# Sharing the turning of h between TensorE and VectorE in the expert tiles of a fused attention, expert and MLP kernel

### What does this kernel compute?

```python
out = np.zeros((N, D), dtype=np.float32)          # N = 4608 tokens, D = 512
for e in range(E):                                # E = 8 experts, F = 1024
    mask = expert_idx == e
    if not mask.any():
        continue
    h = np.maximum(x[mask] @ w1[e], 0.0)
    out[mask] = gate_w[mask, None] * (h @ w2[e])
# before it: x is the output of an attention over packed keys;
# after it: h = out @ w_in; g = h * sigmoid(h); g @ w_out
```

### What was edited?

In tiles 5 to 36 TensorE turns only the first half of h. VectorE takes the second half from bank 1 and writes it turned into bank 4, by 16 transposes of 32 partitions x 128 elements; the relu of that half is done in the split. x is split into two buffers in turn, a tile ahead. VectorE's order becomes: relu of the first half, the 16 transposes, copy of y, split of h, turning and split of x(t+2). In `up`, TensorE fills bank 0 and bank 1 in runs of six matmuls, and waits for VectorE's transposes of the tile before ahead of the first run on bank 1.

```diff
@@ -97,6 +97,7 @@
 T_Y = T_END + 5
 T_ALL = T_Y + NT + 1
 REAL = N // P
+SHARED = range(5, REAL + 1)
 
 
 class Shelf:
@@ -208,6 +209,7 @@
         x_in.append(f.put("x_in1", [P, DM], F32))
         m = bs.behind()
         xT_second = m.put("xT_second", [P, 2, KD, P], F32R)
+        xT_even = m.behind().put("xT_even", [P, 2, KD, P], F32R)
         past_e = m.put("past", [P, NROWT, E], F32)
         ahead = m.put("ahead", [P, NROWT, E + 1], F32)
         back = m.put("back", [P, NROWT], F32)
@@ -310,6 +312,7 @@
         xT_done, xT_hi, xT_lo = sem("xT_done"), sem("xT_hi"), sem("xT_lo")
         up_done, relu_done = sem("up_done"), sem("relu_done")
         up_half, relu_half = sem("up_half"), sem("relu_half")
+        h_turned = sem("h_turned")
         hT_done, hT_hi, hT_lo = sem("hT_done"), sem("hT_hi"), sem("hT_lo")
         down_done = sem("down_done")
         y_kept, y_out = sem("y_kept"), sem("y_out")
@@ -547,6 +550,7 @@
                 if t == NT - 7:
                     load_y(0, 0)
                 elif t == NT - 6:
+                    sp.wait_ge(up_done, SHARED[-1] + 1)
                     load_y(0, 1)
                 elif t == NT - 5:
                     load_y(1, 0)
@@ -882,6 +886,38 @@
                                    c == 0, c == KD - 1)
                 mm.then_inc(up_done, 1)
 
+            def up_shared(t, x, first=False):
+
+                e = expert(t)
+                pe.wait_ge(xT_lo, t + 1)
+                w = weights[:, bass.ds(pe.snap(e & 1), 1), :, :].rearrange("p o a w -> p (o a) w")
+                pe.wait_ge(relu_done, t)
+                for c0 in range(0, KD, 2):
+                    for n in range(2):
+                        if n and c0 == 0 and not first:
+                            pe.wait_ge(h_turned, t - SHARED[0])
+                        for c in range(c0, c0 + 2):
+                            if n == 0:
+                                pe.wait_ge(w_done, NCH * e + c + 1)
+                            lo = c * F + n * 512
+                            mm = three(bank[n], lambda a_: x[:, a_, c, :], lambda b_: w[:, b_, lo:lo + 512],
+                                       c == 0, c == KD - 1)
+                mm.then_inc(up_done, 1)
+
+            def turn_first(t):
+
+                pe.wait_ge(relu_done, t + 1)
+                pe.wait_ge(hT_lo, t)
+                for c in range(KF // 2):
+                    mm = pe.transpose(bank[3][:, c * P:(c + 1) * P], h_sb[:, c * P:(c + 1) * P], ident)
+                mm.then_inc(hT_done, 1)
+
+            def shared(t, x, first=False):
+
+                up_shared(t, x, first)
+                down(t - 1, expert(t - 1), False)
+                turn_first(t)
+
             def turn_h(t):
 
                 pe.wait_ge(relu_done, t + 1)
@@ -980,7 +1016,21 @@
             up_second(expert(1))
             down(0, 0, True)
             turn_h(1)
-            with pe.Fori(2, NT - 2) as t:
+            with pe.Fori(2, SHARED[0]) as t:
+                e, e_last = expert(t), expert(t - 1)
+                up(t, e, False)
+                down(t - 1, e_last, False)
+                turn_h(t)
+            shared(SHARED[0], xT, True)
+            with pe.Fori(SHARED[1] // 2, SHARED[-1] // 2) as r:
+                shared(2 * r, xT_even)
+                shared(2 * r + 1, xT)
+            shared(SHARED[-1], xT_even)
+            t = SHARED[-1] + 1
+            up_shared(t, xT)
+            down(t - 1, expert(t - 1), False)
+            turn_h(t)
+            with pe.Fori(SHARED[-1] + 2, NT - 2) as t:
                 e, e_last = expert(t), expert(t - 1)
                 up(t, e, False)
                 down(t - 1, e_last, False)
@@ -1790,13 +1840,62 @@
             dve.tensor_scalar(h_sb[:, 512:F], bank[1], 0.0, None, ALU.max).then_inc(relu_done, 1)
             split_h(0)
 
-            def tile(t, par):
+            def split_ahead(t, x):
+
+                hi = x[:, 0].rearrange("p c k -> p (c k)")
+                dve.wait_ge(xT_done, t + 1)
+                dve.wait_ge(up_done, t - 1)
+                dve.tensor_copy(hi, bank[2]).then_inc(xT_hi, 1)
+                dve.wait_ge(xT_hi, t + 1)
+                dve.tensor_tensor(x[:, 1].rearrange("p c k -> p (c k)"), bank[2], hi.bitcast(F32),
+                                  ALU.subtract).then_inc(xT_lo, 1)
+
+            def relu_first(t):
+
+                dve.wait_ge(up_done, t + 1)
+                dve.wait_ge(hT_done, t)
+                dve.tensor_scalar(h_sb[:, 0:512], bank[0], 0.0, None, ALU.max).then_inc(relu_done, 1)
+
+            def turn_second(t):
+
+                src = bank[1].rearrange("p (c k) -> p c k", k=P)
+                to = bank[4].rearrange("p (c k) -> p c k", k=P)
+                dve.wait_ge(hT_lo, t)
+                for a_ in range(4):
+                    for b_ in range(4):
+                        i, o = slice(32 * a_, 32 * a_ + 32), slice(32 * b_, 32 * b_ + 32)
+                        turned = dve.transpose(to[o, :, i], src[i, :, o])
+                turned.then_inc(h_turned, 1)
+
+            def split_shared(t):
+
+                dve.wait_ge(hT_done, t + 1)
+                dve.wait_ge(h_turned, t + 1 - SHARED[0])
+                dve.wait_ge(down_done, t + 1)
+                hi, src = hT[:, 0].rearrange("p c k -> p (c k)"), ps[:, 3:5, :].rearrange("p n k -> p (n k)")
+                dve.tensor_scalar(hi, src, 0.0, None, ALU.max).then_inc(hT_hi, 1)
+                dve.wait_ge(hT_hi, t + 1)
+                dve.scalar_tensor_tensor(hT[:, 1].rearrange("p c k -> p (c k)"), src, 0.0, hi.bitcast(F32),
+                                         ALU.max, ALU.subtract).then_inc(hT_lo, 1)
+
+            def tile(t, par, x_turned=False):
 
                 relu_h(t)
-                turn_x(t + 1, par)
+                if not x_turned:
+                    turn_x(t + 1, par)
                 split_x(t + 1)
                 keep_y(t - 1)
                 split_h(t)
+
+            def shared(t, par, last=False):
+
+                relu_first(t)
+                turn_second(t)
+                keep_y(t - 1)
+                split_shared(t)
+                turn_x(t + 2, 1 - par)
+                if not last:
+                    split_ahead(t + 2, xT_even if par else xT)
 
             tile_starts()
             tile(1, 0)
@@ -1806,9 +1905,13 @@
             tile(3, 0)
             tile(4, 1)
             gates_out()
-            with dve.Fori(2, NT // 2 - 3) as r:
+            turn_x(SHARED[0] + 1, 0)
+            split_ahead(SHARED[0] + 1, xT_even)
+            with dve.Fori(2, REAL // 2 - 1) as r:
                 for par in range(2):
-                    tile(2 * r + 1 + par, par)
+                    shared(2 * r + 1 + par, par)
+            shared(SHARED[-1] - 1, 0)
+            shared(SHARED[-1], 1, True)
 
             def split_last(half):
 
@@ -2010,7 +2113,7 @@
                 dve.tensor_tensor(halves(o_sb[2 * par + 1]), halves(bank[q]), cb[:, 0:2, :], ALU.add).then_inc(o_kept, 1)
 
             for t in range(NT - 6, NT - 1):
-                tile(t, 1 - t % 2)
+                tile(t, 1 - t % 2, t == SHARED[-1] + 1)
                 if t in (NT - 5, NT - 4):
                     q = t - NT + 5
                     for j in range(2):
```

### What does the profiler show before the change?

One profiled execution on the slowest core, in us unless ns is written; L12 is line 12 of the kernel. 1 busy time (PEld: TensorE's weight loads), 2 busy tenths in 40 slices (PEclk: granted clock), 3 DMA queues, 4 the chain that ended last, 5 costly groups with the idle time before them and its releaser, 6 DMA issues. The chain is left out here.

```text
span 1412.2 us, 27707 instructions
## 1 busy us (share of the span) xinstructions
PE 1378.3 (98%) x9507; PEld 1243.6 (88%) x9508; DVE 977.2 (69%) x1410; ACT 460.6 (33%) x681; POOL 662.7 (47%) x519
## 2 busy tenths in 40 slices
PE   7999999999999999999999999999999999999998
PEld 4666678878888888887999999999999999999998
DVE  5888555545555555576887777787797778777874
ACT  4887400240001120203333334344453333333331
POOL 2466707797622770507677777776541011101111
PEclk9999999999999999999999999999999999999999
DMA  9994764886733662635545554554674343334330
GB/s 353 364 360 150 249 169 110 240 265 156 211 97 104 201 212 71 152 72 194 149 119 129 141 133 120 141 134 121 226 240 140 118 145 123 136 117 144 123 137 38
DMA packets 296475, 233.22 MB, mean 165 GB/s; under 512 B 173656, under 2 KB 256984, under 8 KB 288864
## 3 DMA queue, kind: packets, MB, share of 16 engines
q1 hardware_dynamic: 261424, 154.88, 37.9%
q10 hardware_dynamic: 26736, 58.65, 12.7%
q0 software_dynamic: 8256, 18.96, 3.6%
HBM read 145.01 MB, written 87.42 MB: 165 GB/s over the span
## 5 line engine op out<-in xcount | busy, mean ns | idle before, releaser
L862 PE MATMUL ps<-wf,xf 128*128 128x256 f32 x3024 | 365.0, 284 | 4.2 <-DVE xf L1941 4.0
L862 PEld LDWEIGHTS ps<-wf,xf 128*128 128x128 f32 x3024 | 364.5, 193 | 4.6 <-ACT cb L1398 4.2
L862 PE MATMUL ps<-xf,wf 128*128 128x256 f32 x2646 | 319.8, 284 | 0.4 <-ACT cb L1343 0.4
L862 PEld LDWEIGHTS ps<-xf,wf 128*128 128x128 f32 x2646 | 318.4, 192 | 1.0 <-ACT cb L1343 0.8
L862 PE MATMUL ps<-weights,xT 128*128 (+1 forms) x1008 | 243.2, 397 | 6.8 <-POOL weights L2083 2.6
L862 PE MATMUL ps<-weights,hT 128*128 (+1 forms) x1032 | 241.4, 390 | 1.5 <-DVE hT L1822 1.5
L862 PEld LDWEIGHTS ps<-weights,hT 128*128 128x128 f32 x1032 | 193.7, 188 | 42.0 <-issue 1.8
L862 PEld LDWEIGHTS ps<-weights,xT 128*128 128x128 f32 x1008 | 186.8, 189 | 46.7 <-issue 9.9
L2251 POOL DMA_INDIRECT out<-o_sb,tok_u x36 | 39.4, 1094 | 315.7 <-DVE o_sb L1991 265.6
L2083 POOL TENSOR_TENSOR weights<-stage,weights 128x1024 fp32r<-128x1024 f32 x56 | 132.6, 2400 | 113.3 <-ACT weights L1231 113.3
L1231 ACT CAST weights<-stage 128x1024 fp32r<-128x1024 f32 x56 | 57.9, 1052 | 373.3 <-PE ps L862 195.7
(11 more groups left out here) (233 smaller groups left out, 1712.3 us busy)
## 6 DMA issues: line engine op xcount, KB each, us to landing
g_rows<-h SPq DMA_DIRECT2D x144, 256.0 KB, 2.6
raw<-g_rows SPq DMA_DIRECT2D x36, 1024.0 KB, 4.9
stage<-w ACTq DMA_DIRECT2D x53, 512.0 KB, 4.3
w_forms<-fm ACTq DMA_DIRECT2D x16, 896.0 KB, 5.0
y_rows<-y_sb SPq DMA_DIRECT2D x43, 256.0 KB, 3.6
x_in<-x_rows SPq DMA_DIRECT2D x164, 64.0 KB
wf_f<-w_forms SPq DMA_DIRECT2D x11, 896.0 KB, 6.3
q_sb<-qT SPq DMA_DIRECT2D x8, 1152.0 KB, 9.8
```

What stands on the lines that cost most here:

```text
L862: mm = pe.matmul(o, left(a_), right(b_), start=first and n == 0, stop=last and n == 2)
```

### How fast was the old version?

| What | Value |
|---|---|
| time, median of 3 runs | 1413.74 us (1413.12 to 1414.6) |
| time of the profiled execution, its span | 1414.09 us, 1412.2 us |
| busy share: PE, PEld, DVE, POOL, ACT | 98%, 88%, 69%, 47%, 33% |
| granted TensorE clock over the span | 0.997 |
| busy in 450 to 500 us, in the tiles: PE, DVE | 50.00 us, 27.73 us |
| matmuls of `up` and of `down`, mean | 397 ns, 390 ns (pipelined, so that they overlap) |
| VectorE's operations on 128x512, on 128x1024 | 692 ns, about 1224 ns |

### What happened to the run time?

New time over old: 0.9904, so faster.

The changed kernel takes 1400.45 us (median of 4 runs, 1398.69 to 1401.75); the kernel before, run beside it, 1413.43 us. The ratio is 0.9904, with a 95% interval of 0.9892 to 0.9917: 13.0 us less.

The account below looks back on a forecast made before the run. TensorE was taken to bound the changed tiles: 16 us saved over 32 tiles less 3 us lost at the weights' wait leaves 13 us at best, 10 us if a transpose frees only 0.1 us; 12 us expected, 1402 us, range 1397 to 1415.

Parts of the forecast that it names:

- Four fewer free about 0.50 us a tile, 16 us over 32 tiles.: TensorE: eight transposes of h hold its weight loads 1.00 us a tile; dropping four saves 0.50 us, 16 us in all.
- The six tiles ahead of the weights' wait lose their 3 us: Expert weights' wait between tiles 10 and 11: the load began early, so 3 us of the 16 us are given back.
- So the tile stays bound by TensorE.: Changed tile: VectorE's 10.1 us of work with handshakes fits inside TensorE's new 11.3 us, so TensorE sets the pace.
- A transpose should take about 0.33 us and follow the last by about 0.24 us, 3.9 us in all.: VectorE's 16 narrow transposes: 0.33 us each, starting 0.24 us apart, 3.9 us a tile, if 32 partitions cost what 128 do.
- the overlap of 0.09 us: VectorE: an operation needing nothing of the one before starts 0.09 us before that one ends.
- the room of 1.2 us: VectorE in a changed tile: about 10.1 us of work with handshakes, inside a tile of 11.3 us.
- the rest of VectorE's work at 6.2 us: VectorE's work a tile besides the 16 transposes, put at 6.2 us in the slow case.
- The feared case of 0.40 us each: VectorE's transposes without overlap or slowed by strided blocks: 12.6 us a tile, 25 us longer, 1439 us; slower had chance 0.17.
- about 0.35: VectorE's narrow transposes: the time each, in us, at which the change breaks even.

### Why was the prediction right, and where its terms were off?

The forecast was 1402 us and a gain of 12 us; measured were 1400.45 us and 13.0 us. The mechanism was the forecast one, but several terms were off, and the close hit is in part luck.

**What made the kernel faster.** TensorE is the limit in the expert tiles, and it no longer does four of the eight transposes of each h. This is the main cause: with the four put back on TensorE and all the rest of the change kept, the time is 1413.6 us, ratio 0.9996 to the kernel before, and a tile takes 11.79 us again in place of 11.36. The new order on VectorE and x made a tile ahead gain nothing by themselves. They may well be what lets the work fit; that was not tried.

**"Four fewer free about 0.50 us a tile, 16 us over 32 tiles."** Right in kind, a little too large. It halved the 1.00 us from the first weight load of the eight transposes to that of the next `up`; with four transposes the same stretch is 0.56 us (566.56 to 567.12 us), not 0.50. From matmul to matmul the next `up` starts 0.79 us after eight transposes begin and 0.35 us after four. The tile got 0.426 us shorter, 13.6 us over 32 tiles.

**"The six tiles ahead of the weights' wait lose their 3 us", since the load "began before the changed tiles had gained much".** This step was wrong. The run of weight chunks that TensorE waits for is released by TensorE's own `down` of tile 8, and the next `down` behind the wait starts 22 us after that, whatever the tiles do between: 21.7 us before, and 22.3 us with the change, with tiles 5 to 10 left as they were, and with all eight blocks turned on TensorE. What tiles 5 to 8 gain moves the wait forward and is kept; only tiles 9 and 10 lose theirs, 0.9 us. The 0.6 us between 21.7 and 22.3 is a cost that the prediction had not named: the new order of `up` leaves nine matmuls behind the last chunk instead of six. The sum is then (4 + 26) x 0.426 - 0.6 = 12.2 us. Measured were 13.0 us, with an interval from 11.7 to 15.3 us by the ratio. In the two profiled executions the stretch from the `down` of tile 4 to the first product of the MLP got 13.0 us shorter as well (468.26 us, from 204.41 to 672.67, and now 455.26 us, from 203.33 to 658.59), and 0.7 us of it is a single pause that only the trace before has (12.52 us between two `down`, from 385.10 to 397.62 us). So the prediction had a saving too large by 2.4 us and a loss too large by 1.5 us, and the two partly cancelled.

**"So the tile stays bound by TensorE."** Right: with fifteen of VectorE's sixteen narrow transposes (32 partitions by 128 elements each) left out the time is 1400.28 us, and the tile the same 11.36 us. But it was right with almost nothing to spare, as the next step shows.

**"A transpose should take about 0.33 us and follow the last by about 0.24 us, 3.9 us in all."** The first number held, 0.331 us. The second failed: they stand 0.345 us apart and last 5.51 us. It took the overlap of 0.09 us seen between a relu and a transpose for a property of all independent operations. VectorE therefore needs 11.34 us a tile, not 10.1, and the room of 1.2 us that the prediction counted on is 0.02 us. Two more such transposes a tile, 2 x 0.345 = 0.69 us of work, made the tile 0.68 us longer: 12.04 us, and 1418.64 us in all, slower than the kernel before. The forecast of the whole came true although this step was off by 1.6 us a tile, and that was luck: the prediction had put the rest of VectorE's work at 6.2 us, and it is 11.34 - 5.52 = 5.82 us (16 x 0.345 = 5.52). With 6.2 us the transposes as measured would have needed 11.7 us a tile and left almost nothing of the gain. The feared case of 0.40 us each was closer than its place in the text suggests: VectorE begins to set the pace at (11.36 - 5.82) / 16 = 0.346 us a transpose, and the whole gain of a tile would be gone at (11.79 - 5.82) / 16 = 0.373 us, where the prediction had about 0.35.

**Why they don't overlap** is not the transposing (plain copies of the same blocks: 0.299 us each, 0.313 us apart) and not the writing to PSUM (into SBUF: 0.312 us each, 0.326 us apart). What the rows fit is a change of partitions. The sixteen step through the four groups of 32 partitions, so that each reads or writes at another group than the last. The one that follows the relu and stays on the first group does overlap: it starts 0.59 us after a relu of 0.68 us. The only one left in the run with fifteen left out is on the last group, and it starts 0.72 us after a relu of 0.69 us. The turning of x starts 1.25 us after the split of h where the narrow ones wrote the last group of PSUM before it, and 1.14 us after it where they wrote to SBUF. The Trainium skill, page "VectorE: DVE Perf Modes", section "Two Vector instructions with no wait between them", states such a rule as a model: an operation whose start group in a memory differs from the last one read or written there is held until everything before it is done. All four rows agree with it; no run changed the groups alone, so this cause is argued from the rows and not shown by an experiment.

### What carries over to other kernels?

Work taken off the limiting engine is worth what it holds that engine back from its next work, read from start to start, and half of the work need not free half of that: here 1.00 us became 0.56 us. Before moving it, add up the other engine's whole chain for a period, with operations end to end unless the trace shows just these, on these partitions, overlapping; and when it fits, ask by how much, since here two more operations of 0.34 us turned a gain of 13 us into a loss of 5. A wait for another engine's work gives back only what is gained after that work was released, so look up which instruction releases it, and count what is left to do behind its last piece.

### What was not expected of the hardware?

Narrow operations are dear on VectorE: 32 partitions by 128 elements took 0.331 us where 128 partitions by 512 took 0.73 us, a sixteenth of the data for almost half of the time. The price went by elements per partition and a fixed part near 0.2 us, not by partitions: the operations on 128 partitions, 0.69 us for 512 elements each and 1.22 us for 1024, lie on a line that gives 0.29 us for 128 elements (an estimate), and the copies of 128 elements on 32 partitions took 0.299 us. And VectorE without a pause, over 25 tiles, slowed TensorE by nothing: the tile was 11.36 us both with 270.9 us of VectorE work in the 280 us from 300 to 580 us, and with 151.6 us.
